# A product by Strassen's algorithm: seven block products for eight, with the block sums on GpSimd

## The chip, the cores and the metric

The kernel runs on one core of a Trainium2 chip. The metric is device time in microseconds (us), the median of several runs; lower is better. The engines are named as in the profile: PE is TensorE's matmul, PEld its weight load (the stationary operand, which overlaps PE), DVE is VectorE, ACT is ScalarE, POOL is GpSimd, SP is the queue that issues the transfers. SBUF is the memory on the chip, PSUM the banks into which PE accumulates.

## The reference

The program is a retention layer, then a soft mixture of experts, then a gated feed-forward layer. The change concerns the last one, of which this is the reference:

```
n_tokens, d_model, d_ff = (3072, 512, 2048)
...
def _moe2_ref(x, w_in, w_out):
    h = x @ w_in
    g = h * (1.0 / (1.0 + np.exp(-1.702 * h)))
    return (g @ w_out).astype(np.float32)
```

Its input `x` comes out of the mixture as `c @ slot_out`, where `c` has 32 columns (slots). So `x @ w_in` is computed as `c @ (slot_out @ w_in)`, a matrix product over 32 slots instead of 512 features, and the large product that is left is `g @ w_out`: 3072 tokens by 2048 features by 512 outputs.

## The kernel before

Each engine has its own instruction list, written out by hand; semaphores connect them. Up to about 168 us the kernel computes the retention layer and the experts, and PE works against the transfers of the weights `w1` and `w2`. Then the feed-forward layer runs to the end.

`gst` (32 slots stacked four times) holds `slot_out @ w_in`, built in four quarters by `g_parts`, `g_sum`, `store_g_parts`, `store_g_high` and `stack_g`, the last two quarters while the first outputs already run. `cT` holds the slot weights of all tokens.

The tokens go in six blocks of `TB = 512`, and each block runs over `FT2 = 16` feature blocks of 128. One step `(t, f)` is: `hidden` multiplies `gst` and `cT` into one of two PSUM banks (one matmul of 128x512), two steps ahead of its use; ACT takes the sigmoid (`gate`), DVE multiplies it with the bank (`gated`, tile `gf`), ACT rounds that to fp32r (`gated_high`, tile `ghi`), DVE forms the remainder (`gated_low`, tile `glo`). `output` then multiplies by `w_out`, which is split in the same way into `whi` and `wlo`: for each of four groups of 128 tokens three matmuls of 128x512, high by high, high by low and low by high, into four PSUM banks that accumulate over the 16 feature blocks. In the first block each step also splits its own 128 rows of `w_out` (`split_hi` on ACT, `split_lo` on DVE). `store_out` copies the four banks, half on ACT and half on DVE, and SP sends them out.

POOL scales keys and queries in the retention layer and zeroes two tiles; in the feed-forward layer it has nothing to do.

Of the kernel before, what the change touches and what calls it, by code (L numbers as in the profile page):

```python
# [42 lines left out]
TB = 512  # L43
NTB = N // TB
JT = TB // P
EPS = 1e-9
GATE = 1.702
# [15 lines left out]
def build(nc, qkv, phi, w1, w2, w_in, w_out, decay, qtab_d, small_d, out):  # L63
    with ExitStack() as ctx:
# [11 lines left out]
        def sem(name):  # L76
# [56 lines left out]
        QF, HF = FT2 // 4, FT2 // 2  # L133
        wins = [at(f"win_{n}", [KT, 512], base + o) for n, o in
                enumerate((6 * SLOT, 6 * SLOT + SLOT // 2, 0, SLOT // 2))]
        w_at = (MISC, MISC + 8192, MISC + 24576, MISC + 32768)
        wraw = [at(f"wraw_{n}", [QF, D], o) for n, o in enumerate(w_at)]
        wlo = [at(f"wlo_{n}", [QF, D], o, F32R) for n, o in enumerate(w_at)]
        whi = [slot(f"whi_{n}", i, [2 * QF, D], F32R) for n, i in enumerate((2, 3))]


        ghi = at("ghi", [4, TB], base + 4 * SLOT, F32R)
        glo = at("glo", [4, TB], base + 4 * SLOT + SLOT // 2, F32R)
        sg = at("sg", [2, TB], base + 5 * SLOT)
        gf = at("gf", [2, TB], base + 5 * SLOT + 4096)
        ot = at("ot", [JT, D], base + 5 * SLOT + 8192)
# [19 lines left out]
        wout_in = [sem(f"wout_in{n}") for n in range(4)]  # L166
# [71 lines left out]
        def _(sp):  # L238
# [83 lines left out]
            sp.dma_start(wins[0][:], w_in[0]).then_inc(win_in[0], 16)  # L322
            sp.wait_ge(w2_done, 2)
            sp.dma_start(wraw[0][:], w_out[0]).then_inc(wout_in[0], 16)
            for n in range(1, 4):
                if n == 2:
                    sp.wait_ge(cT_done, TILES // 4)
                sp.dma_start(wins[n][:], w_in[n]).then_inc(win_in[n], 16)
                sp.dma_start(wraw[n][:], w_out[n]).then_inc(wout_in[n], 16)

            with sp.Fori(0, NTB) as t:
                for j in range(JT):
                    sp.wait_ge(ot_ready[j % 2], 2 * t + j // 2 + 1)
                    sp.dma_start(out[t * JT + j], ot[:, j, :]).then_inc(out_sent, 16)
# [3 lines left out]
        def _(pool):  # L338
# [36 lines left out]
            nc.gpsimd.memset(hT[0][:], 0.0).then_inc(hT_zeroed, 1)  # L375

        @block.tensor
        def _(pe):
# [221 lines left out]
            def g_parts(n):  # L600

                pe.wait_ge(win_in[n], 16)
                for k in range(KT):
                    last = pe.matmul(bank[32 * k:32 * k + 32, 2, :], sloutT[:, k, :], wins[n][:, k, :],  # L604
                                     start=True, stop=True)
                last.then_inc(gpart_done, 1)

            def g_sum(n):

                pe.wait_ge(gpart_stored, n + 1)  # L610
                pe.matmul(bank[:, 3, :], i44, gpart[:], start=True, stop=True).then_inc(g_done, 1)  # L611

            def hidden(t, f):
                v = t * FT2 + f
                if needed(v - 1):
                    pe.wait_ge(gf_ready, v - 1)
                pe.matmul(bank[:, f % 2, :], gst[:, P * f:P * f + P], cT[:, bass.ts(t, TB)],  # L619
                          start=True, stop=True).then_inc(h2_done, 1)  # L620

            def output(t, f):

                v = t * FT2 + f
                first = isinstance(v, int) and v == 0
                lo = wlo[f // QF][:, f % QF, :]
                hi = whi[f // HF][:, f % HF, :]
                parts = ((ghi, hi), (ghi, lo), (glo, hi))
                pe.wait_ge(ghi_ready, v + 1)
                if not first:  # L630
                    pe.wait_ge(glo_ready, v + 1)

                order = [(j, i) for i in range(3) for j in range(JT)] if first else \
                        [(j, i) for j in range(JT) for i in range(3)]
                for j, i in order:
                    if first and i == 1 and j == 0:
                        pe.wait_ge(wlo_ready, 1)
                    if first and i == 2 and j == 0:
                        pe.wait_ge(glo_ready, 1)
                    if f == 0 and i == 0 and needed(2 * t - 1 + j // 2):  # L640
                        pe.wait_ge(ot_ready[j % 2], 2 * t - 1 + j // 2)
                    left, right = parts[i]
                    last = pe.matmul(bank[:, 4 + j, :], left[:, f % 4, P * j:P * j + P], right,  # L643
                                     start=(f == 0 and i == 0), stop=(f == FT2 - 1 and i == 2))
                    if f == FT2 - 1 and i == 2:
                        last.then_inc(out_done, 1)
# [4 lines left out]
            g_sum(0)  # L651
            turn_c(4)
            turn_c(5)
            pe.wait_ge(g_stored, 1)
            hidden(0, 0)
            hidden(0, 1)
            g_parts(1)
            pe.wait_ge(cT_stored, TILES // 4)

            def token_block(t):  # L660
                first = isinstance(t, int) and t == 0
                for f in range(FT2):
                    if f + 2 < FT2:
                        if first and (f + 2) % 4 == 0:
                            pe.wait_ge(g_stored, (f + 2) // 4 + 1)
                        hidden(t, f + 2)
                    elif not isinstance(t, int) or t < NTB - 1:
                        hidden(t + 1, f + 2 - FT2)
                    if first and f in (0, 5, 9):
                        g_sum(f // 4 + 1)  # L670
                    if first and f in (3, 7):
                        g_parts(f // 4 + 2)
                    if first and f > 0:
                        pe.wait_ge(wlo_ready, f + 1)
                    output(t, f)

            token_block(0)
            with pe.Fori(1, NTB - 1) as t:
                token_block(t)
            token_block(NTB - 1)  # L680

        @block.scalar
        def _(act):
# [62 lines left out]
            nc.scalar.activation(col[:, 5:6], ident[:, 0:1], ACT.Sigmoid)  # L746
# [5 lines left out]
            def store_g_high(n):  # L752
                act.wait_ge(g_done, n + 1)
                copy(gst[:, 512 * n:512 * n + 512], bank[:, 3, :]).then_inc(g_high, 1)

            def split_hi(f):

                if f % QF == 0:
                    act.wait_ge(wout_in[f // QF], 16)
                copy(whi[f // HF][:, f % HF, :], wraw[f // QF][:, f % QF, :]).then_inc(whi_ready, 1)  # L760

            def store_g_parts(n):
                act.wait_ge(gpart_done, n + 1)
                if n > 0:
                    act.wait_ge(g_done, n)
                copy(gpart[:], bank[:, 2, :]).then_inc(gpart_stored, 1)

            def gate(t, f):
                v = t * FT2 + f
                act.wait_ge(h2_done, v + 1)  # L770
                nc.scalar.activation(sg[:, f % 2, :], bank[:, f % 2, :], ACT.Sigmoid, scale=GATE).then_inc(sg_ready, 1)  # L771

            def gated_high(t, f):
                act.wait_ge(gf_ready, t * FT2 + f + 1)
                copy(ghi[:, f % 4, :], gf[:, f % 2, :]).then_inc(ghi_ready, 1)

            def store_out(t):
                if needed(64 * t):
                    act.wait_ge(out_sent, 64 * t)
                for j in (0, 2):  # L780
                    act.wait_ge(out_done, 4 * t + j + 1)
                    copy(ot[:, j, :], bank[:, 4 + j, :]).then_inc(ot_ready[0], 1)
# [5 lines left out]
            store_g_high(0)  # L788
            store_cT(4)
            store_cT(5)  # L790
            act.wait_ge(w2_done, E)
            for f in range(FT2):
                gate(0, f)
                split_hi(f)
                if f in (0, 5, 9):
                    store_g_parts(f // 4 + 1)
                gated_high(0, f)
                if f in (1, 6, 10):
                    store_g_high(f // 4 + 1)
            with act.Fori(1, NTB) as t:  # L800
                for f in range(FT2):
                    gate(t, f)
                    gated_high(t, f)
                    if f == 1:
                        store_out(t - 1)
# [241 lines left out]
```

## Time and profile before

| what | value |
|---|---|
| median of 3 runs | 464.61 us (463.74 to 465.34) |
| profiled execution | 464.29 us, span 462.4 us |
| PE busy | 451.8 us, 98% of the span |
| DVE, ACT, POOL busy | 49%, 40%, 11% |
| granted TensorE clock, mean | 0.996 |

The span runs from the first to the last instruction of the profiled execution; its own time is 1.9 us longer, for what lies around it. Busy shares are means over the whole program; POOL's 11% lie before the feed-forward layer.

### The profile page before, as it was taken

The page shows a single profiled execution, that of the slowest core. Times are in us where ns is not written, and L with a number is a line of the kernel's source. Part 1 is how long each engine was busy: PE and PEld are TensorE (multiplying, and loading weights), DVE is VectorE, ACT ScalarE, POOL GpSimd, SP SyncE. Part 2 cuts the span into 40 slices and gives each one's busy share as a digit, 9 for nine tenths or more (in the row PEclk, how much of TensorE's full clock was granted, in tenths as well). Part 3 has the DMA queues.
Part 4 walks back from the last instruction along what each step waited for, and adds up shares of the span by engine and source line. Part 5 has one row for each costly group of instructions (what it writes and reads, how often), then busy time and mean ns, then how long its engine had stood idle before and what let it go on. Part 6 is the DMA issues. An engine that isn't in the chain of part 4 may idle for free.

```text
span 462.4 us, 8435 instructions
## 1 busy us (share of the span) xinstructions
PE 451.8 (98%) x3358; PEld 359.1 (78%) x3358; DVE 225.2 (49%) x399; ACT 184.6 (40%) x342; POOL 49.5 (11%) x52
## 2 busy tenths in 40 slices
PE   6999999999899999999999999999999999999997
PEld 6898889898743257778888888888888888888885
DVE  1554736565371047666544454445444544454442
ACT  1223333333212076655544454444444444454442
POOL 2535425253010000000000000000000000000000
PEclk9999999999999999999999999999999999999999
DMA  8999999999989995000200020002000200020002
GB/s 300 309 410 394 407 369 414 401 373 403 341 303 390 426 378 220 1 0 0 93 0 2 0 91 0 0 0 91 0 0 0 91 0 0 0 91 1 0 1 91
DMA packets 17453, 73.88 MB, mean 160 GB/s; under 512 B 1936, under 2 KB 2192, under 8 KB 12944
## 3 DMA queue, kind: packets, MB, share of 16 engines
q1 hardware_dynamic: 17136, 72.69, 40.7%
q10 hardware_dynamic: 288, 0.77, 0.5%
q8 instruction: 22, 0.36, 0.3%
q14 instruction: 7, 0.06, 0.0%
HBM read 67.16 MB, written 6.29 MB: 159 GB/s over the span
## 4 chain that ended last, share of the span: by engine, by line
PE 96%; DMA 2%; ACT 1%; DVE 0%; issue 0%; SPq 0%; ACTq 0%
PE bank L643 57%; PE bank L386 6%; PE bank L411 5%; PE bank L619 5%; PE bank L398 4%; PE bank L549 3%; PE bank L579 3%; PE bank L436 3%; PE bank L427 2%; PE bank L445 2%; DMA ring<-in_qkv_dram 2%; PE bank L514 1%; PE bank L456 1%; PE bank L611 1%; PE bank L451 1%; PE bank L604 1%
## 5 line engine op out<-in xcount | busy, mean ns | idle before, releaser
L643 PE MATMUL bank<-whi,ghi 128*128 128x512 f32 x384 | 151.0, 394 | 0.0
L643 PE MATMUL bank<-whi,glo 128*128 128x512 f32 x384 | 149.0, 389 | 0.0
L643 PE MATMUL bank<-wlo,ghi 128*128 128x512 f32 x384 | 149.0, 389 | 0.0
L962 DVE TENSOR_TENSOR gf<-bank,sg 128x512 f32<-128x512 f32 x96 | 66.3, 691 | 67.5 <-ACT sg L771 67.2
L969 DVE TENSOR_TENSOR glo<-gf,ghi 128x512 fp32r<-128x512 f32 x96 | 66.5, 693 | 64.9 <-ACT ghi L688 64.9
L771 ACT ACTIVATE sg<-bank 128x512 f32<-128x512 f32 x96 | 57.3, 597 | 80.3 <-PE bank L619 80.3
L688 ACT ACTIVATE ghi<-gf 128x512 fp32r<-128x512 f32 x96 | 60.8, 633 | 66.9 <-DVE gf L962 66.9
L643 PEld LDWEIGHTS bank<-whi,ghi 128*128 128x128 f32 x384 | 72.1, 188 | 18.7 <-issue 2.4
L643 PEld LDWEIGHTS bank<-wlo,ghi 128*128 128x128 f32 x384 | 72.1, 188 | 15.2 <-issue 0.5
L643 PEld LDWEIGHTS bank<-whi,glo 128*128 128x128 f32 x384 | 72.1, 188 | 15.1
L817 DVE TENSOR_TENSOR probs<-bank,dmask 128x512 f32<-128x512 f32 x48 | 30.9, 686 | 29.6 <-PE bank L386 29.6
L619 PE MATMUL bank<-cT,gst 128*128 (+1 forms) x96 | 37.4, 391 | 0.9 <-DVE gst L950 0.5
L386 PE MATMUL bank<-ring 64*128 64x128 f32 x384 | 28.8, 291 | 2.7 <-DMA ring<-in_qkv_dram 2.7
L688 ACT ACTIVATE x<-bank 128x512 f32<-128x512 f32 x24 | 14.3, 598 | 42.7 <-PE bank L436 42.7
L362 POOL TENSOR_TENSOR qd<-ring,qtab 128x512 f32<-128x512 f32 x20 | 25.6, 1279 | 41.8 <-PE bank L386 38.4
L386 PEld LDWEIGHTS bank<-ring 64*128 64x128 f32 x384 | 24.1, 193 | 7.4 <-issue 4.2
L829 DVE TENSOR_TENSOR state<-bank,small 64x256 f32<-64x256 f32 x40 | 16.9, 422 | 24.0 <-PE bank L427 23.3
L411 PE MATMUL bank<-probs,ring 128*64 128x128 f32 x384 | 26.9, 284 | 0.0
L353 POOL TENSOR_TENSOR kd<-ring,small 128x512 f32<-128x512 f32 x20 | 20.9, 1045 | 23.4 <-DMA ring<-in_qkv_dram 16.8
L398 PE MATMUL bank<-qd,state 128*128 128x128 f32 x160 | 22.4, 283 | 0.7 <-issue 0.7
L688 ACT ACTIVATE xT<-bank 128x512 f32<-128x512 f32 x24 | 14.3, 597 | 21.8 <-PE bank L411 21.8
L619 PEld LDWEIGHTS bank<-cT,gst 128*128 128x128 f32 x96 | 17.9, 188 | 5.6 <-issue 1.2
(99 smaller groups left out, 312.4 us busy)
## 6 DMA issues: line engine op xcount, KB each, us to landing
ring<-in_qkv_dram SPq DMA_DIRECT2D x44, 512.0 KB, 7.2
w1a<-in_w_dram SPq DMA_DIRECT2D x16, 1024.0 KB, 9.2
w<-in_w_dram SPq DMA_DIRECT2D x11, 1024.0 KB, 9.8
out_dram<-ot SPq DMA_DIRECT2D x24, 256.0 KB, 2.1
w<-in_w_dram SPq DMA_DIRECT2D x10, 512.0 KB, 7.6
win<-in_w_in_dram SPq DMA_DIRECT2D x4, 1024.0 KB, 13.4
wraw<-in_w_out_dram SPq DMA_DIRECT2D x4, 1024.0 KB, 13.3
ring<-in_qkv_dram SPq DMA_DIRECT2D x4, 256.0 KB, 7.2
```

Of the source, the lines that this page charges most:

```text
L353: nc.gpsimd.tensor_tensor(kd[:, (5 * b + c) % 2, :].rearrange("p (h d) -> p h d", h=H), k.rearrange("p (h d) -> p h d", h=H), ktab[:, c, : ...
L362: nc.gpsimd.tensor_tensor(qd[:, g % 2], qT, qtab[:], ALU.mult).then_inc(qd_ready, 1)
L386: last = pe.matmul(heads(j)[:, p, :], kT[64 * j:64 * j + 64, p, :], qT[64 * j:64 * j + 64, p, :], start=True, stop=True)
L398: pe.matmul(ps_y[:, p, :], state[:, p, :], qd[:, g % 2, p, :], start=(p == 0), stop=False, skip_group_check=True)
L411: last = pe.matmul(ps_y[64 * j:64 * j + 64, p, :], v[:, 64 * h:64 * h + 64], probs[:, g % 2, j, p, :], start=(c == 0 and p == 0), stop=(p ...
L619: pe.matmul(bank[:, f % 2, :], gst[:, P * f:P * f + P], cT[:, bass.ts(t, TB)], start=True, stop=True).then_inc(h2_done, 1)
L643: last = pe.matmul(bank[:, 4 + j, :], left[:, f % 4, P * j:P * j + P], right, start=(f == 0 and i == 0), stop=(f == FT2 - 1 and i == 2))
L688: return nc.scalar.activation(dst, src, ACT.Copy)
L771: nc.scalar.activation(sg[:, f % 2, :], bank[:, f % 2, :], ACT.Sigmoid, scale=GATE).then_inc(sg_ready, 1)
L817: nc.vector.tensor_tensor(probs[:, g % 2, j], heads(j), dmask[:, j], ALU.mult).then_inc(probs_ready, 1)
L962: nc.vector.tensor_tensor(gf[:, f % 2, :], bank[:, f % 2, :], sg[:, f % 2, :], ALU.mult).then_inc(gf_ready, 1)
L969: nc.vector.tensor_tensor(glo[:, f % 4, :], gf[:, f % 2, :], ghi[:, f % 4, :].bitcast(F32), ALU.subtract).then_inc(glo_ready, 1)
```

## The change

`g @ w_out` is done by Strassen's algorithm in Winograd's form. A step now takes 256 tokens and two feature blocks, `f` and `f + 8`: the gate has four blocks of 128x128 (tile `z`, places 0 to 3) and the weights four of 128x256 (tile `wraw[p]`, places 0 to 3; `p` is `f`). Four sums of gate blocks (places 4 to 7) and four of weight blocks are formed, seven pairs are multiplied instead of eight, each in three matmuls as before, now of 128x256, and the seven accumulated products are combined by seven additions at the end of each block of tokens. There are 12 blocks of 8 steps, 96 steps as before, written out without a loop.

- The gate is one ACT instruction (an approximated Gelu, which is `h * sigmoid(1.702 h)`), where a sigmoid on ACT and a multiplication on DVE were.
- POOL forms the four gate sums of every step (`gate_sums`, three instructions) and three of the four weight sums of each of the eight pieces of `w_out` (`weight_sums`, two instructions); DVE forms the fourth (`last_weight_sum`).
- The split of `w_out` covers seven blocks per piece, 128x1792, where it was 128x512 for each of 16 rows.
- The gate split is in two parts, `_a` for the three plain blocks and `_b` for the four sums. A step's `hidden` runs three steps ahead, into one PSUM bank, as two matmuls of 128x256.
- `w_out` comes in 16 transfers instead of 4, and the quarters of `w_in` in another order (`G_ORDER`).

```diff
-TB = 512
+TB = 256
 NTB = N // TB
+HP = FT2 // 2
+STEPS = NTB * HP
+HD = D // 2
+P1, P2, P3, P4, P5, P6, P7 = (0, 0), (2, 2), (6, 1), (1, 6), (3, 3), (5, 5), (4, 4)
+G_ORDER = (0, 2, 1, 3)
...
+            load_win(0)
+            load_wout(0)
+            load_win(1)
+            sp.wait_ge(w2_done, 1)
+            load_wout(1)
+            load_wout(2)
+            sp.wait_ge(w2_done, 8)
+            load_win(2)
+            load_wout(3)
+            sp.wait_ge(gpart_done, 1)
+            load_win(3)
+            for p in range(4, HP):
+                load_wout(p)
...
+            def weight_sums(p):
+
+                w = wraw[p]
+                pool.wait_ge(wout_in[p], 32)
+                nc.gpsimd.tensor_tensor(w[:, 4:6, :], w[:, 0:1, :].broadcast_to([P, 2, HD]), w[:, 1:3, :],
+                                        ALU.subtract).then_inc(t1_ready, 1)
+                pool.wait_ge(t1_ready, p + 1)
+                nc.gpsimd.tensor_tensor(w[:, 6, :], w[:, 2, :], w[:, 4, :], ALU.subtract).then_inc(t2_ready, 1)
+
+            def gate_sums(n):
+
+                a = z[n % 4]
+                pool.wait_ge(gated, n + 1)
+                nc.gpsimd.tensor_tensor(a[:, 4, :], a[:, 0, :], a[:, 2, :], ALU.add).then_inc(s1_ready, 1)
+                pool.wait_ge(s1_ready, n + 1)
+                nc.gpsimd.tensor_tensor(a[:, 5:7, :], a[:, 0:8:4, :], a[:, 1:2, :].broadcast_to([P, 2, P]),
+                                        ALU.subtract).then_inc(s2_ready, 1)
+                pool.wait_ge(s2_ready, n + 1)
+                nc.gpsimd.tensor_tensor(a[:, 7, :], a[:, 3, :], a[:, 6, :], ALU.subtract).then_inc(s4_ready, 1)
+
+            weight_sums(0)
+            weight_sums(1)
+            for n in range(STEPS):
+                gate_sums(n)
+                if n + 2 < HP:
+                    weight_sums(n + 2)
...
+            def hidden(n):
+                t, f = divmod(n, HP)
+                if n > 0:
+                    pe.wait_ge(gated, n)
+                for j in range(2):
+                    at_f = P * (f + HP * j)
+                    last = pe.matmul(bank[:, 0, TB * j:TB * j + TB], gst[:, at_f:at_f + P],
+                                     cT[:, TB * t:TB * t + TB], start=True, stop=True)
+                last.then_inc(h2_done, 1)
+
+            def product(n, which, to, opens, done=None):
+
+                t, f = divmod(n, HP)
+                a, b = which
+                parts = ((ghi[n % 4][:, a, :], whi[f][:, b, :]),
+                         (ghi[n % 4][:, a, :], wlo[f][:, 1 + b, :]),
+                         (glo[n % 4][:, 1 + a, :], whi[f][:, b, :]))
...
+            def product_step(n):
...
+                if f == 0 and t > 1:
+                    pe.wait_ge(out_ready[1], t - 1)
+                pe.wait_ge(ghi_a, n + 1)
+                pe.wait_ge(glo_a, n + 1)
+                if n < HP:
+                    pe.wait_ge(whi_ready, n + 1)
+                    pe.wait_ge(wlo_ready, n + 1)
...
+                product(n, P1, bank[:, 1 + s, low], True)
+                product(n, P2, bank[:, 1 + s, high], False, p12_done)
...
+                if n + 3 < STEPS and n != 1:
+                    hidden(n + 3)
+                pe.wait_ge(ghi_b, n + 1)
+                pe.wait_ge(glo_b, n + 1)
+                product(n, P6, bank[:, 2 + s, low], True)
...
+            for n in range(STEPS):
+                product_step(n)
...
+            def split_weights(p):
+
+                act.wait_ge(t4_ready, p + 1)
+                copy(whi[p][:], wraw[p][:, 1:8, :]).then_inc(whi_ready, 1)
+
+            def gate(n):
+                act.wait_ge(h2_done, n + 1)
+                nc.scalar.activation(z[n % 4][:, 0:4, :].rearrange("p a t -> p (a t)"), bank[:, 0, :],
+                                     ACT.Gelu_apprx_sigmoid).then_inc(gated, 1)
...
+                gate(n)
+                if n > 0:
+                    high_b(n - 1)
+                high_a(n)
...
+                if 0 < n < HP:
+                    split_weights(n)
...
+            def low_a(n):
+                dve.wait_ge(ghi_a, n + 1)
+                dve.wait_ge(s2_ready, n + 1)
+                dve.wait_ge(s4_ready, n + 1)
+                nc.vector.tensor_tensor(glo[n % 4][:, 1:4, :], z[n % 4][:, 1:4, :], ghi[n % 4][:, 0:3, :].bitcast(F32),
+                                        ALU.subtract).then_inc(glo_a, 1)
...
+                if n > 0:
+                    low_b(n - 1)
+                low_a(n)
+                if n + 1 < HP:
+                    last_weight_sum(n + 1)
...
+                if 0 < n < HP:
+                    split_weights(n)
...
+                if t > 0 and f == 2:
+                    combine(t - 1)
+                if t > 0 and f == 3:
+                    combine_rest(t - 1)
```

`combine` (three additions) and `combine_rest` (four) read the accumulated products from PSUM and two copies that ACT makes (`c1`, `c4`), and write the output tile `ot`; in the last block they run after the last step.

POOL's list, at the point where it ended before, first as it was (`kd` and `qd` are the scaled keys and queries, the memsets zero tiles of the expert stage):

```order
L353 TENSOR_TENSOR kd_52<-ring_50,small_71 128x512
L362 TENSOR_TENSOR qd_53<-ring_50,qtab_56 128x512
L373 MEMSET hT_high_59 128x1024
L375 MEMSET hT_low_58 128x1024
L64 UNCONDITIONAL_BRANCH
```

and as it is now, from the same memset on (`wraw_2` is the third piece of `w_out`, `z_0` the gate of step 0):

```order
L415 MEMSET hT_low_58 128x1024
L421 TENSOR_TENSOR wraw_0_103<-wraw_0_103 128x512
L424 TENSOR_TENSOR wraw_0_103<-wraw_0_103 128x256
L421 TENSOR_TENSOR wraw_1_104<-wraw_1_104 128x512
L424 TENSOR_TENSOR wraw_1_104<-wraw_1_104 128x256
L430 TENSOR_TENSOR z_0_127<-z_0_127 128x128
L432 TENSOR_TENSOR z_0_127<-z_0_127 128x256
L435 TENSOR_TENSOR z_0_127<-z_0_127 128x128
L421 TENSOR_TENSOR wraw_2_105<-wraw_2_105 128x512
L424 TENSOR_TENSOR wraw_2_105<-wraw_2_105 128x256
L430 TENSOR_TENSOR z_1_128<-z_1_128 128x128
```

Two pieces are summed ahead, then a gate and a piece alternate until all eight pieces are done; from step 6 on only the three gate instructions are left.

DVE's list in the first block, before (two steps):

```order
L962 TENSOR_TENSOR gf_117<-bank,sg_116 128x512
L955 TENSOR_TENSOR wlo_1_109<-wraw_1_105,whi_0_112 128x512
L969 TENSOR_TENSOR glo_115<-gf_117,ghi_114 128x512
L962 TENSOR_TENSOR gf_117<-bank,sg_116 128x512
L955 TENSOR_TENSOR wlo_2_110<-wraw_2_106,whi_1_113 128x512
```

and now, two steps of the first block:

```order
L1080 TENSOR_TENSOR glo_2_133<-z_2_129,ghi_2_137 128x512
L1075 TENSOR_TENSOR glo_3_134<-z_3_130,ghi_3_138 128x384
L1063 TENSOR_TENSOR wraw_4_107<-wraw_4_107 128x256
L1068 TENSOR_TENSOR wlo_3_114<-wraw_3_106,whi_3_122 128x1792
L1080 TENSOR_TENSOR glo_3_134<-z_3_130,ghi_3_138 128x512
L1075 TENSOR_TENSOR glo_0_131<-z_0_127,ghi_0_135 128x384
L1063 TENSOR_TENSOR wraw_5_108<-wraw_5_108 128x256
L1068 TENSOR_TENSOR wlo_4_115<-wraw_4_107,whi_4_123 128x1792
```

Where a step had one operation with a PSUM operand (`bank`) and two with both operands in SBUF, it now has four, all with both operands in SBUF, one of them 3.5 times as long.

PE's list in a step, before (the first triple of a step and what stands ahead of it):

```order
L619 MATMUL bank<-cT_66,gst_67 128x512
L643 MATMUL bank<-whi_0_112,ghi_114 128x512
L643 MATMUL bank<-wlo_0_108,ghi_114 128x512
L643 MATMUL bank<-whi_0_112,glo_115 128x512
L643 MATMUL bank<-whi_0_112,ghi_114 128x512
```

and now, in step 2, around its `hidden` matmuls:

```order
L701 MATMUL bank<-whi_2_121,ghi_2_137 128x256
L701 MATMUL bank<-wlo_2_113,ghi_2_137 128x256
L701 MATMUL bank<-whi_2_121,glo_2_133 128x256
L689 MATMUL bank<-cT_66,gst_67 128x256 x2
L701 MATMUL bank<-whi_2_121,ghi_2_137 128x256
L701 MATMUL bank<-wlo_2_113,ghi_2_137 128x256
L701 MATMUL bank<-whi_2_121,glo_2_133 128x256
```

A step had 13 matmuls of 512 columns (one `hidden`, four triples); it has 23 of 256 (two `hidden`, seven triples), each with its own weight load.

## Rows read from the trace of the kernel before

**Rows 1.** Profile page, part 1: busy us, share of the span, instructions.
```profile
PE 451.8 (98%) x3358; PEld 359.1 (78%) x3358; DVE 225.2 (49%) x399; ACT 184.6 (40%) x342; POOL 49.5 (11%) x52
```

**Rows 2.** Profile page, part 4, the chain that ended last, by engine.
```profile
PE 96%; DMA 2%; ACT 1%; DVE 0%; issue 0%; SPq 0%; ACTq 0%
```

**Rows 3.** Timeline of PE, one step of the loop: start us, us, engine, line.
```profile
302.65 0.39 PE L619 MATMUL bank<-cT,gst 128*128 x1
...
305.60 0.39 PE L619 MATMUL bank<-cT,gst 128*128 x1
```

**Rows 4.** Waits, 222 to 462 us: us in total, times, longest; PE's only row.
```profile
PEld bank L643 <- DVE ot L977: 1.4, 5, 0.3
```

**Rows 5.** Timeline, weight loads of 128 columns with little streaming behind each.
```profile
162.36 0.97 PEld L597 LDWEIGHTS bank<-small,slout 128*128 128x128 f32 x8
...
125.27 1.42 PEld L456 LDWEIGHTS bank<-small 128*128 128x128 f32 x12
```

**Rows 6.** Groups by line and shape: count | busy us, mean ns | idle before.
```profile
L597 PEld LDWEIGHTS bank<-small,slout 128*128 128x128 f32 x8 | 1.0, 191 | 0.0
...
L969 DVE TENSOR_TENSOR glo<-gf,ghi 128x512 fp32r<-128x512 f32 x96 | 66.5, 693 | 64.9 <-ACT ghi L688 64.9
L688 ACT ACTIVATE ghi<-gf 128x512 fp32r<-128x512 f32 x96 | 60.8, 633 | 66.9 <-DVE gf L962 66.9
L771 ACT ACTIVATE sg<-bank 128x512 f32<-128x512 f32 x96 | 57.3, 597 | 80.3 <-PE bank L619 80.3
...
L362 POOL TENSOR_TENSOR qd<-ring,qtab 128x512 f32<-128x512 f32 x20 | 25.6, 1279 | 41.8 <-PE bank L386 38.4 <-DMA qtab<-in_qtab_dram 3.4
...
L353 POOL TENSOR_TENSOR kd<-ring,small 128x512 f32<-128x512 f32 x20 | 20.9, 1045 | 23.4 <-DMA ring<-in_qkv_dram 16.8 <-DMA small<-in_small_dram 6.6
...
L688 ACT ACTIVATE lt<-bank 128x128 f32<-128x128 f32 x24 | 6.6, 277 | 9.7 <-PE bank L445 9.7
...
L928 DVE TENSOR_TENSOR cst<-cn,cst 128x768 f32<-128x768 f32 x1 | 1.0, 959 | 0.0
...
L340 POOL MEMSET acc<- 128x512 f32 x1 | 0.5, 526 | 0.0
...
L341 POOL MEMSET dsum<- 128x32 f32 x1 | 0.1, 127 | 0.0
```

**Rows 7.** Line 846: duration ns min/median/max; then the timeline around its longest.
```profile
L846 DVE TENSOR_TENSOR col<-col x4: 158/161/789, 47.5 to 124.3; 128x1 f32<-128x1 f32 x4
...
101.68 1.28 POOL L362 TENSOR_TENSOR qd<-ring,qtab 128x512 f32<-128x512 f32 x1 [2.32 <-PE bank L386]
102.27 0.68 DVE L817 TENSOR_TENSOR probs<-bank,dmask 128x512 f32<-128x512 f32 x1
...
102.92 1.04 POOL L353 TENSOR_TENSOR kd<-ring,small 128x512 f32<-128x512 f32 x1
...
103.18 0.79 DVE L846 TENSOR_TENSOR col<-col 128x1 f32<-128x1 f32 x1
```

**Rows 8.** Timeline at the loop's start and the end of its first block.
```profile
167.42 0.69 DVE L950 TENSOR_TENSOR gst<-bank,gst 64x512 fp32r<-64x512 f32 x1 [3.65 <-ACT gst L688]
...
171.18 1.48 PE L643 MATMUL bank<-whi,ghi 128*128 128x512 f32 x4
...
222.78 0.39 PE L619 MATMUL bank<-cT,gst 128*128 x1
```

**Rows 9.** Timeline of DVE, two multiplications back to back.
```profile
69.22 1.29 DVE L817 TENSOR_TENSOR probs<-bank,dmask 128x512 f32<-128x512 f32 x2 [0.62 <-PE bank L386]
```

**Rows 10.** Timeline of the end.
```profile
458.62 0.39 PE L643 MATMUL bank<-whi,glo 128*128 128x512 f32 x1
459.05 0.69 DVE L977 COPY ot<-bank 128x512 f32<-128x512 f32 x1 [0.60 <-PE bank L643]
```

**Rows 11.** Stretches: us, busy PE, PEld, DVE, ACT, POOL, clock, DMA share, GB/s.
```profile
0.00:10.00 10.00, 6.01 (x38) 5.53 (x40) 1.29 (x2) 1.28 (x1) 2.61 (x11) 0.99 0.79 284
...
180.00:182.00 2.00, 2.00 (x13) 0.76 (x12) 1.53 (x4) 1.53 (x4) 0.00 (x0) 1.00 0.05 20
```

More of the change, by code:

```diff
@@ L605, in g_parts @@
                                      start=True, stop=True)
                 last.then_inc(gpart_done, 1)
[L608 to L646, printed above, removed]
@@ new lines, in product @@
+            def product(n, which, to, opens, done=None):
[4 more added lines that the diff above has]
+                         (glo[n % 4][:, 1 + a, :], whi[f][:, b, :]))
+                for i, (left, right) in enumerate(parts):
+                    last = pe.matmul(to, left, right, start=(opens and f == 0 and i == 0),
+                                     stop=(f == HP - 1 and i == 2), skip_group_check=True)
+                if done is not None and f == HP - 1:
+                    last.then_inc(done, 1)
+                return last
@@ L651, in _ @@
             g_sum(0)
+            g_parts(1)
             turn_c(4)
+            g_sum(1)
             turn_c(5)
[L654 to L657, printed above, removed]
             pe.wait_ge(cT_stored, TILES // 4)
[L660 to L680, printed above, removed]
+            pe.wait_ge(g_stored, 2)
+            hidden(0)
+            hidden(1)
+            g_parts(2)
+            hidden(2)
+            g_sum(2)
+            for n in range(STEPS):
+                product_step(n)
         @block.scalar
@@ L768, in gate, with store_g_parts @@
[L768 to L782, printed above, removed]
+            def store_g_parts(i):
+                act.wait_ge(gpart_done, i + 1)
+                if i > 0:
+                    act.wait_ge(g_done, i)
+                copy(gpart[:], bank[:, (2, 6, 4, 6)[i], :]).then_inc(gpart_stored, 1)
@@ L986, in _, with stack_g @@
-            with dve.Fori(1, NTB) as t:
-                for f in range(FT2):
-                    gated(t, f)
-                    gated_low(t, f)
-                    if f == 1:
-                        store_out(t - 1)
-            store_out(NTB - 1)
+            def stack_g(i):
+                at_n = 512 * G_ORDER[i]
+                low = gst[64:128, at_n:at_n + 512]
+                dve.wait_ge(g_high, i + 1)
+                nc.vector.tensor_tensor(low, bank[64:128, (3, 1, 5, 4)[i], :], low.bitcast(F32),
+                                        ALU.subtract).then_inc(g_stored, 1)
@@ L995, in constants @@
+            low_b(STEPS - 1)
+            combine(NTB - 1)
+            combine_rest(NTB - 1)
 def constants():
```

261 lines of the change are left out of this document (166 added, 95 removed).

## Prediction, before the changed kernel ran

> **What bounds the kernel now.** I read the busy table first, then the chain that ended last, then one step of the feed-forward loop, then who waits in it. PE is busy for 98% of the span [rows 1] and makes up 96% of the chain [rows 2]; the reader is to see that both say the same. Busy alone would not settle it, since matmuls overlap, but the waits do: from 222 to 462 us the only row of PE or its weight loads is 1.4 us behind DVE's copies of the output [rows 4]. So in the loop the time is the matmul stream. From one `hidden` matmul to the next are 305.60 - 302.65 = 2.95 us [rows 3] for 13 matmuls: 227 ns for each 512 columns. The granted clock is at its upper level, 2.4 GHz (1.00 in [rows 11]), at which 512 columns are 213 ns; 13.6 ns per matmul are something else. The first product begins at 171.18 us, the last matmul ends at 458.62 + 0.39 = 459.0 [rows 8, 10].
>
> **PE's part of the change.** A step has 23 matmuls of 256 columns where it had 13 of 512, so 11.5 against 13 in columns. What one of 256 columns with its own weight load costs has no row. Below: half of 227 is 113.5 if everything scales, but eight weight loads of 128 columns with little streaming behind them take 0.97 us, the last of them 0.191 of it [rows 5, 6], so (0.97 - 0.19)/7 = 0.111 us is the pace of the loads, and twelve others give (1.42 - 0.19)/11 = 0.112. Above: if the 13.6 ns stay whole, 106.7 + 13.6 = 120.3 ns. I take the middle, 115.7 ns: 23 x 0.1157 = 2.66 us a step, between 2.55 and 2.77. The whole gain lies in 2.95 - 2.66 = 0.29 us a step.
>
> **What the other engines get.** Prices first [rows 6]. DVE subtracts 512 elements in 693 ns and 768 in 959, so 1.04 ns for one more: 0.43 us for 256, 0.56 for 384, 2.02 for 1792. ACT copies 512 in 633 ns, gates 512 in 597, and 128 in 277, so 0.83 ns for one more: 0.53 for 384, 1.70 for 1792. POOL needs 1279 ns for 512 with two full operands and 1045 where one repeats; for short ones there is no row: from below a share by length (0.26 for 128), from above no shrinking at all (1.28). Memsets of 32 and 512 elements (127 and 526 ns) leave 0.10 us that doesn't shrink; with it 128 take 0.39 and 256 take 0.69, which I use.
>
> So a step's gates cost POOL 0.39 + 0.69 + 0.39 = 1.47 us and DVE 0.56 + 0.69 = 1.25; a piece of `w_out` costs POOL 1.28 + 0.69 = 1.97 and DVE 0.43 + 2.02 = 2.45. ACT has 0.60 + 0.53 + 0.63 = 1.76 a step, and 1.70 more for a piece.
>
> **POOL and DVE at once.** The question is whether these two run side by side. Line 846 of DVE, one element per row with both operands in SBUF, takes 158 to 161 ns, and once 789: it starts at 103.18 while POOL's product of keys runs (102.92 to 103.96) and ends at 103.97 [rows 7]. The multiplication just ahead, with one operand in PSUM, lies beside POOL's at 101.68 and takes its usual 0.68. So DVE operations with two SBUF operands wait for POOL's, and those with PSUM don't. All of DVE's new work in the first block, and `low_a` and `low_b` of every step, has two. The delayed operation ended 0.01 us after POOL's record, though it takes 0.16 alone, so a change of hands overlaps by 0.15.
>
> The Trainium skill ("SBUF — State Buffer", Who interferes with whom) says that a VectorE instruction with two SBUF inputs contends with a GpSimd instruction that reads SBUF, and that whoever starts first holds the shared port for its whole instruction while the other fully blocks. The row agrees in kind, but shows 0.15 us of overlap. Taken word for word, without overlap, the rule gives the time of the third rival below, 478 us, instead of the 461 of the sum.
>
> **The first block.** A step with a piece needs the port for 1.47 + 1.25 + 1.97 + 2.45 = 7.14 us in nine instructions; with seven changes of hands that is 7.14 - 1.05 = 6.1 us, against 2.66 on PE. Eight pieces and eight steps: 8 x 6.1 = 48.7, less the sums of the first two pieces on POOL (3.9), which run while DVE only waits: 44.8 us. This work starts for DVE behind its `stack_g`, at 167.42 + 0.69 = 168.1 [rows 8]. In between lies a hole: `split_weights(0)` on ACT stands behind one more quarter of `gst` than before, some 2 us, and takes 1.70, so DVE gets it at about 171.9, 3.4 us after the last weight sum. 168.1 + 44.8 + 3.4 = 216.3 for the last split; step 7 then runs 2.7 us: 219. The holes while DVE waits for ACT's 1.70 us copies I put at 1: step 8 begins at 220. Before, the same outputs (half of the first block, which took 222.78 - 171.18 = 51.6 us with its own `w_out` work) were ready 23 us earlier: this is the price of the change.
>
> **The other 88 steps.** Port: 1.47 + 1.25, plus one eighth of the one `combine` operation with two SBUF operands, 0.05, makes 2.77 us, less four changes of hands, 0.6: 2.2 us, below PE's 2.66. DVE in all: 1.25 and seven additions of 0.43 per block, 0.38 a step; ACT 1.76 and two copies a block. All hidden under 2.66, because PE's operands are made three steps ahead. If that cover were gone, each would cost its excess over 2.66, 88 times. `hidden` with its single bank waits for the gate of the step before (0.6 us), issued a whole step earlier: hidden too; without that cover it would cost about 0.9 us a step. Waits that the change adds: PE's on `out_ready` (two blocks old by then), ACT's on `p4_done`, with `gate` and `high_b` queued behind it (about 0.3 us, a step and a half of cover). The 16 `w_out` transfers carry the same bytes; all had come by 182 us [rows 11], and POOL reaches the last piece only near 205. The one transfer that PE could meet is the third quarter of `w_in`, before step 0, which waits for longer on the split.
>
> **The end.** Behind the last matmul stand four dependent additions, 4 x 0.43 = 1.7 us, where one copy of 0.69 stood; then the transfer as before, from 459.74 to the span's end at 462.4, 2.7 us.
>
> **Sum.** 220 + 88 x 2.66 (234.2) + 0.3 (the last matmul's drain) + 1.7 + 2.7 = 458.9 us of span, and 1.9 around it: 460.8 us. The profiled execution is 0.3 us below the median of the runs, which I leave out. Against 464.6 that is 0.8% less; 0.3% is about what a measurement here can tell from no change.
>
> **Rivals.** *No exclusion*: POOL and DVE run side by side. A first-block step then costs its longest engine: DVE 3.70, less four overlaps of 0.08 between its own neighbours (two of 686 ns take 1.29 [rows 9]): 3.4; ACT and POOL the same. From a first product near 176 to 204 instead of 220: 444.8 us. For it: only one row shows the wait. Against it: that row ends to 10 ns with POOL's.
>
> *The pace is 120 ns.* The extra 13.6 ns belong to each matmul, not to its columns: 88 x (2.77 - 2.66) = 9.3 us more, 470. For it: nothing says that the excess scales. Against it: the pace of 0.111 includes full weight loads. At 111 ns the sum is 451. The sum meets the time before at 117.4 ns.
>
> *The port binds to the end* (the other side): hands change without overlap, or POOL's short operations have a larger fixed part. At 2.77 us a step the port sets all 88: 243.8, and the first block loses its 8.4 us of overlap: step 8 at 228, in all 478 us. It decides from the point where the port's work in a step passes 2.66, that is 0.5 us above my sum. For it: POOL's short operations have no row. Against it: the 0.15 of overlap.
>
> *Weight loads in the open*: a load of 191 ns that can't overlap the matmul ahead, 23 x 0.19 = 4.4 us a step, above 600 us. The eight loads in 0.97 us speak against it.
>
> The clock is a risk of small size: PE is busy for 2.7 of 6.1 us in the first block, and no row shows the loop so idle. In the first 10 us, PE is busy for 6.0 at a clock of 0.99 [rows 11]. At the lower level a step would take 5.3 us, still under 6.1; only step 7 and what follows it would pay, some 3 us.
>
> **How the numbers follow.** Forecast 0.46 (451 to 466 as the pace runs), no exclusion 0.19 (436 to 454), pace of 120 ns 0.18 (466 to 472), port to the end 0.15 (470 to 485), weight loads 0.02. The predicted time is the forecast's, 460.8. The range leaves out half of the no-exclusion case's faster side and the upper part of the port's: 444 to 475. Faster by over 0.3% is below 463.2: most of the forecast (0.39) and all of no exclusion, 0.58; within 0.3%: 0.08; slower: 0.34.
>
> **What would show it.** In the first block, DVE and POOL rows that end with each other and steps of about 6 us on PE, waiting for `wlo`; right if step 8 begins near 220, no exclusion if near 204. After it, matmuls 0.111 to 0.120 apart and PE without waits; a PE that waits for `glo` in each step would say that the port binds. DVE's 128x1792 near 2.0 us, POOL's 128x128 near 0.39. The prediction is wrong if the pace lies outside its two ends, or if POOL's operations are paid again somewhere that I took for hidden.

## The result, and the profile after

The changed kernel takes 471.19 us (median of 4 runs, 470.83 to 471.77) against 464.18 of the kernel before beside it (463.46 to 465.34): a ratio of 1.015, with an interval of 1.0125 to 1.0175. It is slower, where the forecast was 460.8. The profiled execution takes 470.83 us, with a span of 469.0.

The busy table of its page [rows 1]:

```profile
PE 441.5 (94%) x4318; PEld 395.8 (84%) x4318; DVE 264.7 (56%) x471; ACT 222.7 (47%) x442; POOL 277.2 (59%) x356
```

The chain that ended last, by engine [rows 2]:

```profile
PE 81%; POOL 8%; DMA 6%; DVE 2%; ACT 1%; issue 1%; SPq 0%; DVEq 0%
```

PE is busy for 10 us less than before, in a span that is 7 us longer: matmul time was saved and more idle time was added. POOL has come into the chain with 8%, some 38 us; DMA has gone from 2 to 6% by one transfer of 19.3 us, a quarter of `w_in`, behind which PE stood idle for at most 1.1 us. The stretches (us, then busy PE, PEld, DVE, ACT, POOL, granted clock, DMA share, GB/s) say where PE's idle time lies:

```profile
180.00:190.00 10.00, 7.02 (x48) 4.89 (x40) 9.45 (x8) 6.60 (x11) 9.61 (x10) 0.92 0.01 4
190.00:200.00 10.00, 6.79 (x43) 6.62 (x44) 9.48 (x8) 5.45 (x8) 9.69 (x8) 0.83 0.00 0
200.00:210.00 10.00, 4.86 (x30) 4.39 (x29) 9.54 (x8) 5.56 (x7) 9.61 (x9) 0.78 0.01 2
210.00:220.00 10.00, 8.98 (x51) 8.57 (x52) 9.55 (x9) 5.26 (x9) 7.63 (x9) 0.71 0.00 0
220.00:240.00 20.00, 20.00 (x169) 20.00 (x168) 15.36 (x24) 12.03 (x25) 16.88 (x23) 1.00 0.08 28
```

From 180 us on DVE looks busy for 95% of the time (until 220) and POOL for 96% (until 210), and PE waits for them; from 220 on PE is busy without a gap. Both halves of that are read more closely below. One step of the first block on POOL and on DVE (start us, us):

```profile
195.89 2.39 POOL L432 TENSOR_TENSOR z<-z 128x256 f32<-128x256 f32 x1
198.36 0.79 POOL L435 TENSOR_TENSOR z<-z 128x128 f32<-128x128 f32 x1
199.11 1.29 POOL L421 TENSOR_TENSOR wraw<-wraw 128x512 f32<-128x512 f32 x1
200.48 0.92 POOL L424 TENSOR_TENSOR wraw<-wraw 128x256 f32<-128x256 f32 x1
201.36 0.63 POOL L430 TENSOR_TENSOR z<-z 128x128 f32<-128x128 f32 x1
...
195.42 2.28 DVE L1068 TENSOR_TENSOR wlo<-wraw,whi 128x1792 fp32r<-128x1792 f32 x1
197.62 1.21 DVE L1080 TENSOR_TENSOR glo<-z,ghi 128x512 fp32r<-128x512 f32 x1
199.28 1.53 DVE L1075 TENSOR_TENSOR glo<-z,ghi 128x384 fp32r<-128x384 f32 x1 [0.46 <-POOL z L435]
200.74 0.94 DVE L1063 TENSOR_TENSOR wraw<-wraw 128x256 f32<-128x256 f32 x1
```

These are durations of instructions that stand still for part of their time, and a reader should not take them for work. POOL's 128x256 sum, 0.74 us where it runs alone, begins while DVE's split runs and ends 0.6 us after it. `low_a` (128x384, 0.56 alone) begins while POOL's weight sum runs and ends 0.4 after that. The two take turns, as the row of [rows 7] had said.

And one step of the rest on PE, from `hidden` to `hidden`:

```profile
300.56 0.40 PE L689 MATMUL bank<-cT,gst 128*128 128x256 f32 x2
300.80 0.28 PE L701 MATMUL bank<-whi,ghi 128*128 128x256 f32 x1
300.92 0.28 PE L701 MATMUL bank<-wlo,ghi 128*128 128x256 f32 x1
301.04 0.28 PE L701 MATMUL bank<-whi,glo 128*128 128x256 f32 x1
...
303.32 0.28 PE L689 MATMUL bank<-cT,gst 128*128 128x256 f32 x1
```

303.32 - 300.56 = 2.76 us for 23 matmuls: 0.120 us each [rows 3: 2.95 us for 13]. No row of PE stands among the waits from 222 us to the end. The first product of step 8 and the last product of all:

```profile
222.20 0.28 PE L701 MATMUL bank<-whi,ghi 128*128 128x256 f32 x1
...
464.24 0.28 PE L701 MATMUL bank<-whi,glo 128*128 128x256 f32 x1
```

### The profile page after: what moved, and what is told of

Same layout as the page of the kernel before. It is cut to its first block, busy times and chain, and to the rows that moved or that the text cites. A ratio compares the mean times of both kernels' runs of the same rounds, so it can differ in the third digit from the quotient of the medians.

```text
span 469.0 us, 10615 instructions
## 1 busy us (share of the span) xinstructions
PE 441.5 (94%) x4318; PEld 395.8 (84%) x4318; DVE 264.7 (56%) x471; ACT 222.7 (47%) x442; POOL 277.2 (59%) x356
## 4 chain that ended last, share of the span: by engine, by line
PE 81%; POOL 8%; DMA 6%; DVE 2%; ACT 1%; issue 1%; SPq 0%; DVEq 0%
PE bank L701 48%; PE bank L453 5%; PE bank L478 5%; PE bank L689 4%; PE bank L465 4%; DMA win<-in_w_in_dram 4%; PE bank L616 3%; POOL z L432 3%; PE bank L503 3%; PE bank L494 2%; POOL wraw L421 2%; PE bank L512 2%; DMA ring<-in_qkv_dram 2%; POOL z L435 1%; PE bank L581 1%; POOL wraw L424 1%
## 5 line engine op out<-in xcount | busy, mean ns | idle before, releaser
L701 PE MATMUL bank<-whi,ghi 128*128 128x256 f32 x672 | 193.1, 287 | 7.7 <-DVE wlo L1068 7.6
L701 PE MATMUL bank<-wlo,ghi 128*128 128x256 f32 x672 | 192.3, 286 | 0.0
L701 PE MATMUL bank<-whi,glo 128*128 128x256 f32 x672 | 192.3, 286 | 0.0
L701 PEld LDWEIGHTS bank<-whi,ghi 128*128 128x128 f32 x672 | 131.2, 195 | 10.7 <-issue 9.6
L701 PEld LDWEIGHTS bank<-wlo,ghi 128*128 128x128 f32 x672 | 131.2, 195 | 0.0
L432 POOL TENSOR_TENSOR z<-z 128x256 f32<-128x256 f32 x96 | 106.8, 1113 | 7.5
L1075 DVE TENSOR_TENSOR glo<-z,ghi 128x384 fp32r<-128x384 f32 x96 | 63.4, 660 | 84.8 <-POOL z L435 84.8
L772 ACT ACTIVATE ghi<-z 128x384 fp32r<-128x384 f32 x192 | 99.8, 569 | 9.5 <-POOL z L435 9.3
L430 POOL TENSOR_TENSOR z<-z 128x128 f32<-128x128 f32 x96 | 53.4, 557 | 49.4 <-ACT z L854 48.4
L1080 DVE TENSOR_TENSOR glo<-z,ghi 128x512 fp32r<-128x512 f32 x96 | 73.8, 768 | 15.2 <-ACT ghi L772 14.9
L435 POOL TENSOR_TENSOR z<-z 128x128 f32<-128x128 f32 x96 | 49.7, 517 | 7.5
```

The source lines that it names most:

```text
L430: nc.gpsimd.tensor_tensor(a[:, 4, :], a[:, 0, :], a[:, 2, :], ALU.add).then_inc(s1_ready, 1)
L432: nc.gpsimd.tensor_tensor(a[:, 5:7, :], a[:, 0:8:4, :], a[:, 1:2, :].broadcast_to([P, 2, P]), ALU.subtract).then_inc(s2_ready, 1)
L435: nc.gpsimd.tensor_tensor(a[:, 7, :], a[:, 3, :], a[:, 6, :], ALU.subtract).then_inc(s4_ready, 1)
L701: last = pe.matmul(to, left, right, start=(opens and f == 0 and i == 0), stop=(f == HP - 1 and i == 2), skip_group_check=True)
L772: return nc.scalar.activation(dst, src, ACT.Copy)
L1075: nc.vector.tensor_tensor(glo[n % 4][:, 1:4, :], z[n % 4][:, 1:4, :], ghi[n % 4][:, 0:3, :].bitcast(F32), ALU.subtract).then_inc(glo_a, 1)
```

## The experiments

**Does the first block wait for the turns of POOL and DVE?** In the first run (e1) DVE's operations of the first block take one operand from a PSUM bank that nothing else uses by then. To free that bank, the last quarter of `gst` is built in bank 4 instead of 6, with one wait more on DVE:

```
+            free = bank[:, 6, 0:HD]
-  wlo[p][:, 1:8, :], wraw[p][:, 1:8, :], whi[p][:].bitcast(F32)
+  wlo[p][:, 1:8, :], free.unsqueeze(1).broadcast_to([P, 7, HD]), whi[p][:].bitcast(F32)
   (glo of steps 0 to 7 and the last weight sum of pieces 1 to 7 in the same way)
-                to = bank[:, (2, 6, 4, 6)[i], :]
+                to = bank[:, (2, 6, 4, 4)[i], :]
```

> In the first block DVE's four operations read one operand from a free PSUM bank instead of the second one in SBUF (the remainders glo and wlo and the last weight sum of that block are then taken from wrong values; the number and size of the instructions stay; only the last weight sum of piece 0 is as before). Theory, exclusion on SBUF: DVE no longer stands in line with POOL, so a first-block step falls from 6.2 us to its longest engine, 3.4 to 3.9 us, and step 8 begins between 202 and 207 us instead of 222.2; the steps behind it stay at 2.76 us, so 452 to 456 us in all. Rival, no exclusion (the long POOL and DVE rows have another cause, such as the wait for ACT's copies): steps of 6.0 to 6.2 us and 471 us in all.

It took 458.56 us (one run). The `hidden` matmuls that stand in steps 3, 4 and 8 of the changed kernel, then those in steps 3, 4, 5 and 8 of this run:

```profile
198.99 0.40 PE L689 MATMUL bank<-cT,gst 128*128 128x256 f32 x2
205.17 0.40 PE L689 MATMUL bank<-cT,gst 128*128 128x256 f32 x2
...
222.92 0.40 PE L689 MATMUL bank<-cT,gst 128*128 128x256 f32 x2
```
```profile
193.73 0.42 PE L689 MATMUL bank<-cT,gst 128*128 128x256 f32 x2
197.59 0.40 PE L689 MATMUL bank<-cT,gst 128*128 128x256 f32 x2
201.43 0.40 PE L689 MATMUL bank<-cT,gst 128*128 128x256 f32 x2
...
210.65 0.40 PE L689 MATMUL bank<-cT,gst 128*128 128x256 f32 x2
```

A step falls from 6.18 us to 3.84, which shows the exclusion. Sizes and number of DVE's operations are the same, and the subtraction costs no less for its operand in PSUM: the split of 128x1792 takes 2.02 us here, and 2.03 in the changed kernel where DVE has its turn first (at 172.17 us). The `hidden` matmul of step 8 stands at 210.65 instead of 222.92, so step 8 begins 12.3 us earlier, at 209.9, which is 3 to 8 us later than expected: step 0, in which the last quarter of `gst` is built, takes 7.9 us, hardly less than the 8.4 of the changed kernel, while steps 1 to 7 take 2.8 to 3.9. The Trainium skill ("SBUF — State Buffer", Who interferes with whom) says that a VectorE instruction with at most one SBUF input, outside its two-port modes, doesn't contend with GpSimd; this run agrees, by the 2.3 us that a step lost.

**What sets the pace of 0.120?** Three runs (e2, e3 and e5, in the order of the sizes below) change the size of the product's matmuls, from the second step of each block on:

```
-  last = pe.matmul(to, left, right, ...)
+  cols, outs = (P, HD) if f == 0 else (64, 256)  |  (128, 128)  |  (64, 128)
+  last = pe.matmul(to[0:cols, 0:outs], left[:, 0:cols], right[:, 0:outs], ...)
```

> From the second step of each block on, each product's stationary operand has 64 columns instead of 128 (half of the output rows get only the first step's products). Theory, fixed excess: the 13.3 ns belong to each matmul whatever the weight load costs, so matmuls of 256 columns stay 0.120 us apart. Rival, weight loads set the pace: with half the columns to load, they fall towards the 0.107 us of the columns alone, 0.107 to 0.113.

> From the second step of each block on, each product streams 128 columns instead of 256 (half of the output columns get only the first step's products). Theory, fixed excess: 53.3 + 13.3 = 0.067 us from one matmul to the next inside a triple. Rival, weight loads set the pace: 0.110 to 0.120 as with 256. The PE time of a step falls to 0.24 + 21 x 0.067 = 1.6 us by the first, so another engine must set the later steps: if POOL and DVE exclude each other, 1.63 of POOL + 1.25 of DVE less four changes of hands of 0.15 = 2.2 to 2.4 us a step; if they do not, ACT's 1.7 to 1.8 us.

> From the second step of each block on, each product has 64 stationary columns and streams 128 (a quarter of the outputs gets all products, the rest only those of the first step). After the runs with half the stationary columns (0.1138 us apart) and half the streamed ones (0.111), the theory is: the pace is a swap of weights that grows with the stationary columns (13.3 ns for 128, 7.1 for 64) plus the longer of the streaming and the next weight load. If the load too grows with the columns (0.098 us for 128, 0.049 for 64), streaming leads and the matmuls are 53.3 + 7.1 = 0.060 us apart; if the load takes the same time for any number of columns, 0.098 + 0.007 = 0.105 us. Rival, a fixed cost in each matmul that is neither: 0.111 as with half the streamed columns.

They took 460.67, 462.3 and 435.06 us, one run each; the readings are those within their traces. One row at each end of a run of equal matmuls in e2, e3 and e5:

```profile
300.18 0.28 PE L702 MATMUL bank<-whi,ghi 128*64 128x256 f32 x1
...
302.45 0.28 PE L702 MATMUL bank<-whi,glo 128*64 128x256 f32 x1
```
```profile
299.73 0.28 PE L702 MATMUL bank<-wlo,ghi 128*128 128x128 f32 x1
...
301.18 0.27 PE L702 MATMUL bank<-whi,glo 128*128 128x128 f32 x1
```
```profile
301.42 0.22 PE L702 MATMUL bank<-wlo,ghi 128*64 128x128 f32 x1
...
301.95 0.22 PE L702 MATMUL bank<-wlo,ghi 128*64 128x128 f32 x1
```

There are 20, 13 and 9 intervals between them. With the two paces known already:

| stationary columns | streamed columns | us from one to the next | streaming alone at 2.4 GHz |
|---|---|---|---|
| 128 | 512 | 0.227 | 0.213 |
| 128 | 256 | 0.120 | 0.107 |
| 64 | 256 | 0.1135 | 0.107 |
| 128 | 128 | 0.1115 | 0.053 |
| 64 | 128 | 0.059 | 0.053 |

The fixed excess is refuted by both of the first two: it would have given 0.120 with 64 stationary columns and 0.067 with 128 streamed ones. The rival's numbers came out, 0.1135 a little above its 0.113, but as the whole story it doesn't hold: loads alone would not let 256 streamed columns cost more than 128. What fits all five rows, with a load time and two remainders to choose, is: the longer of streaming and weight load, plus a remainder that goes by the stationary columns, some 13 ns for 128 and 6 to 7 for 64. 128 columns load in at most 0.111 us; half of them are loaded in at most 0.059, as e5 expected of a load that grows with its columns. The Trainium skill ("TensorE: Matmul & The Clock Gate", LDWEIGHTS) says that the load's time goes by the columns; e5 against e3 agrees, 0.059 us against 0.111.

In e3 a step takes 2.58 us, which PE sets, so the question of what sets a shorter one falls to e5. There PE has some 1.5 us of work a step, and another engine sets it; POOL's operations and one of DVE's from 300 to 360 us (count | busy us, mean ns | idle before):

```profile
L432 POOL TENSOR_TENSOR z<-z 128x256 f32<-128x256 f32 x26 | 25.0, 960 | 2.0
L435 POOL TENSOR_TENSOR z<-z 128x128 f32<-128x128 f32 x26 | 17.9, 690 | 2.0
L430 POOL TENSOR_TENSOR z<-z 128x128 f32<-128x128 f32 x26 | 15.2, 583 | 0.0
...
L1081 DVE TENSOR_TENSOR glo<-z,ghi 128x512 fp32r<-128x512 f32 x26 | 27.1, 1042 | 0.0
```

26 steps in 60 us are 2.31 us a step, with POOL never idle for long. That is the price of the turns, which the forecast had put at 2.2 and below PE's.

**Narrow matmuls without Strassen.** In e6 each product matmul of the kernel before is done as two:

```
+  for h in range(2):
+      half = slice(256 * h, 256 * h + 256)
-  last = pe.matmul(bank[:, 4 + j, :], left[:, f % 4, P * j:P * j + P], right, ...)
+      last = pe.matmul(bank[:, 4 + j, half], left[:, f % 4, P * j:P * j + P], right[:, half], ...)
```

> The kernel before, with each product matmul of 512 columns as two of 256 with the same stationary operand and nothing else changed. If the pace of 0.120 us is what any fp32r matmul of 256 columns with its own weight load takes here, a step takes 24 x 0.120 + 0.227 = 3.11 us instead of 2.95; the first block hides it (3.22 us a step, set by DVE and ACT), the other 80 steps pay 80 x 0.16 = 12.6 us: 476 to 478 us. Rival, the pace belongs to Strassen's operands and their places in SBUF or to POOL's work beside it, and 256 columns cost half of 512: 464 to 466.

479.82 us, a ratio of 1.0323 (1.0307 to 1.0339). Its step:

```profile
301.80 0.40 PE L619 MATMUL bank<-cT,gst 128*128 x1
304.92 0.40 PE L619 MATMUL bank<-cT,gst 128*128 x1
```

3.12 us, where [rows 3] had 2.95: 24 x 0.120 + 0.227 = 3.11. The pace is that of narrow matmuls wherever they stand, not of Strassen's operands or of POOL beside them. That the first block would hide it was wrong: the 14 steps there from the third `hidden` matmul to the 17th take 48.70 us (172.24 to 220.94) where the kernel before takes 46.65 (170.24 to 216.89), 0.15 more for each. So 96 steps pay, not 80, which is the 15.3 us that the runs show.

**A first block without Strassen.** In e4, block 0 is done as plain fp32 products straight from the gate and from `w_out`; POOL sums all eight pieces ahead, ACT and DVE split them meanwhile:

```
+  def plain_step(n):
+      for i in range(2):
+          for j in range(2):
+              pe.matmul(bank[:, 2 + j, :], z[n % 4][:, 2 * i + j, :], wraw[n][:, 2 * i:2 * i + 2, :] (as 512), ...)
...
-  for n in range(STEPS): product_step(n)
+  for n in range(HP): plain_step(n)
+  for n in range(HP, STEPS): product_step(n)
```

> The first block of 256 tokens is done without Strassen: eight steps of four fp32 matmuls of 128x512 straight from the gate and from w_out, no gate sums, no split; the weight sums run ahead on POOL and the weight splits on ACT and DVE beside it; Strassen from step 8 on. Theory (the first block is bound by the port, which this takes out of it; fp32 matmuls of 512 columns take two passes of 0.435 us each): 4 x 2 x 0.435 + 0.24 = 3.7 us a step, step 8 near 201 instead of 222, then 88 x 2.76 = 243, in all 449 to 454 us, faster than both. Rival: the weight sums and splits only move, and delay step 8 or the steps behind it by as much: 465 to 471.

463.69 us (461.69 to 466.0), a ratio of 0.9981 (0.9963 to 0.9999): far from what was expected. A plain step takes 3.67 us, as it should, but the first product begins at 177.39 as in the changed kernel, and step 8 at 209.68; the 201 of the expectation can't be had from there (177.4 + 8 x 3.67 = 206.8 at best). And behind it, in step 11 (with a row of DVE):

```profile
219.85 0.40 PE L687 MATMUL bank<-cT,gst 128*128 128x256 f32 x2
220.37 1.29 DVE L1101 COPY ot<-bank 128x512 f32<-128x512 f32 x2
222.56 0.36 PE L699 MATMUL bank<-whi,ghi 128*128 128x256 f32 x1 [2.31 <-DVE glo L1094]
...
224.06 0.41 PE L699 MATMUL bank<-wlo,ghi 128*128 128x256 f32 x1
224.28 0.41 PE L699 MATMUL bank<-whi,glo 128*128 128x256 f32 x1
```

DVE's last four splits stood among the gates of steps 8 to 11, and its two copies of the plain outputs (1.29 us) right ahead of the `glo` that PE waited 2.31 us for. From 223.5 to 226.8 us the matmuls are 0.213 us apart, at the lower level of the clock (0.50 from 224 to 226).

Two more runs move that work, the copies to step 14 in both. In e7 the plain steps take their feature blocks from one quarter of `gst` at a time; in e8 in an order that also frees the pieces of `w_out` early, and DVE splits them there:

```
   first feature blocks of steps 0 to 7 (e7: each with the next one; e8: the pairs as they stand)
+  PLAIN = (0, 2, 8, 10, 4, 6, 12, 14)
+  PLAIN = ((0, 1), (2, 3), (8, 9), (10, 11), (4, 12), (5, 13), (6, 14), (7, 15))
   DVE's splits of pieces 0 to 7 stand ahead of the gates of step
+  e7: 8, 8, 8, 8, 11, 12, 13, 14
+  e8: 8, 8, 8, 8, 8, 9, 10, 13
```

> The plain first block again, but its eight steps take two feature blocks of one quarter each (0 and 1, 2 and 3, 8 and 9, ...), so that the first needs one quarter of gst instead of two; quarters 1 to 3 are built between the steps; the weight splits on DVE stand two to five steps later, where PE's operands are made ahead. Theory: the first product begins near 171 instead of 177.4, a step takes 3.67 us as measured and the pieces of gst 4 us between them, step 8 begins at 204 to 206 instead of 209.7; without the 4.8 us that step 11 and the low clock behind it lost, 205 + 88 x 2.76 + 4.5 = 452.4 of span, 452 to 457 us in all. Rival: the splits collide with the gates' work wherever they stand, and the stall of some 5 us moves to another step: 458 to 462.

> As e7, but the plain block takes the feature blocks in the order (0, 1), (2, 3), (8, 9), (10, 11), (4, 12), (5, 13), (6, 14), (7, 15), so that DVE may split seven of the eight pieces of w_out before Strassen's steps begin, and one in them instead of four. In e7, four steps with a split took 3.7 to 4.1 us each instead of 2.76 and put the steps behind them 3.6 us back, with POOL's gate sums waiting for DVE's splits. Theory: the collision goes with the splits, into a block in which PE takes 3.67 us a step: 455.2 - 3.6 + (0 to 1) = 451.6 to 452.6 of span, 453 to 455 us in all. Rival: gates and splits collide in the plain block instead, since steps 5 to 7 need the port for the sums of steps 8 to 10 too (4.06 us a step against 3.67): nothing is won, 455.5 to 457.

e7 took 456.3 us, a ratio of 0.9823 (0.9807 to 0.984); e8 453.08, a ratio of 0.9752 (0.9739 to 0.9765). Both lie where their theories had them. In e7 DVE's splits and POOL's sums stand in each other's way (POOL's sum below takes 0.46 us alone), and a step takes the 4.07 us from one split to the next:

```profile
211.67 2.56 DVE L1081 TENSOR_TENSOR wlo<-wraw,whi 128x1792 fp32r<-128x1792 f32 x1
...
215.74 2.56 DVE L1081 TENSOR_TENSOR wlo<-wraw,whi 128x1792 fp32r<-128x1792 f32 x1
216.49 2.12 POOL L436 TENSOR_TENSOR z<-z 128x128 f32<-128x128 f32 x1
...
219.81 2.55 DVE L1081 TENSOR_TENSOR wlo<-wraw,whi 128x1792 fp32r<-128x1792 f32 x1
```

In e8 PE doesn't wait for them. Its first product begins at 169.59 us, step 8 at 203.74, and between and behind these PE is busy throughout, at the upper level of the clock:

```profile
170.00:206.00 36.00, 36.00 (x120) 17.28 (x119) 22.17 (x20) 24.19 (x29) 21.04 (x22) 1.00 0.25 97
206.00:446.00 240.00, 239.89 (x1999) 239.72 (x1999) 146.35 (x248) 139.19 (x277) 178.94 (x256) 1.00 0.07 25
```

So with the first block's price gone the change does win, 2.5%: 88 steps are 88 x (2.95 - 2.76) = 16.7 us shorter, and what is left of the first block and the longer end take a net 5.4 of them. Against the changed kernel step 8 begins 18.5 us earlier, and only 10.5 of these come from shorter steps (34.2 us for the eight instead of 44.6). The other 8.0 are the earlier start: two neighbouring feature blocks need one quarter of `gst`, where a Strassen step with `f` and `f + 8` needs two. In e4, whose plain steps still take such pairs, the first product begins at 177.39.

## Why the prediction was wrong

**The step that failed is PE's pace**, "I take the middle, 115.7 ns: 23 x 0.1157 = 2.66 us a step". It measured 0.120 us and 2.76 a step, within 0.3 ns of the upper bound, 120.3, that the text had worked out and priced as the rival "The pace is 120 ns" (470 us; it came to 470.8 in the profiled execution). From the first product of step 8 to 0.12 us behind the start of the last one are 464.36 - 222.20 = 242.2 us instead of 234.2: 8.0 of the 10.1 us by which the span was missed. These are 2018 matmuls at 0.120 us; the sum counted 2024, though the last three steps have no `hidden`, which hides 0.7 us of the miss. By the prediction's own sum the gain was gone near 117.4 ns, so this term alone set the sign.

The middle was no reading of the rows, but an average of two that don't speak of the same thing. The 0.111 of [rows 5] is the pace where the load takes longer than the streaming; e3 finds the same 0.1115 with 128 streamed columns. Here 256 columns stream for 0.107 us; the loads, which allow a pace of 0.111, don't set the 0.120, and what is paid is the remainder of 13 ns on top of the streaming, as with 512 columns [rows 3]. "The pace of 0.111 includes full weight loads" was true, and was no argument against 0.120. e6 shows that it costs the same without Strassen.

**The first block** went as forecast in kind. POOL and DVE exclude each other (e1), steps 3 and 4 take 6.18 us each for 6.1, and PE waits for `wlo`, five times with 7.6 us in all. Its longest wait there is another, which the prediction didn't have:

```profile
192.17 0.79 PE L689 MATMUL bank<-cT,gst 128*128 128x256 f32 x2 [3.40 <-DVE gst L1056]
```

The last quarter of `gst` comes late because its `stack_g` stands in DVE's list behind a split and two remainders of gates. The chain that ended last doesn't run through it: from 172.7 to 211.6 us it stays on POOL. Step 8 begins at 222.2 instead of 220. POOL's short operations would make up 8 x 0.18 = 1.4 us of that, as an estimate: they take 0.46 us for 128 columns and 0.73 for 256 where they run alone, not 0.39 and 0.69, so 1.65 us for a gate instead of 1.47. The two `stack_g` of 0.69 that stand in DVE's list there were not counted either; how the 2.2 us divide was not tried.

**The clock** fell, as the text allowed for with some 3 us: the granted share is 0.71 from 210 to 220 us, after 10 us in which PE was busy for 4.86, a part of that stretch at 1.2 GHz (256 columns in 0.213 us) and the rest at 2.4. But I find no such price. Before step 7 PE waits 0.71 us for `wlo`, until 219.37, and by then the clock is back at its upper level (1.00 from 216 to 220 us). And in e2, with 0.83 from 210 to 220 us, the `hidden` matmul of step 7 stands at 220.58, against 220.52.

**Where nothing was to be paid, nothing was**: from step 8 on PE never waits, for `glo`, `ghi`, `out_ready` or `hidden`. The rival *port to the end* decides at 2.66 by the forecast and at 2.76 in fact; e5 puts the turns at 2.31 us a step, so the margin of about 0.5 was right. *No exclusion* is refuted by e1, *weight loads in the open* by 0.120. The end took 469.0 - 464.36 = 4.6 us for the 4.7 of the sum.

## What to carry to other kernels

An algorithm that saves multiplications by smaller blocks has to be priced by the measured pace of the smaller matmul: two of 256 columns cost 0.240 us where one of 512 costs 0.227, which took 7/8 to 0.925 before anything else was paid. Where two bounds rest on different limits (here a load and a stream), ask which limit holds at the size in question, and don't take their middle. Work that is done once per weight but must be finished before a pipeline can start (here sums and splits on two engines that take turns) is worth keeping off the first block altogether: here that, with the earlier start that plain steps allow, took the time from 471.2 to 453.1 us, more than the shorter steps bring.

## What the runs showed of the hardware that was not expected

The remainder of 13 ns is gone at the lower level of the clock: there matmuls of 256 columns are 0.213 us apart (in the changed kernel from 211 to 215 us, where the granted clock is 0.50), which is their streaming at 1.2 GHz and no more. In e3, products of 128 streamed columns are 0.213 us apart there too (granted clock 0.50 from 207.0 to 208.8 us):

```profile
206.91 0.41 PE L702 MATMUL bank<-whi,glo 128*128 128x128 f32 x1
207.12 0.41 PE L702 MATMUL bank<-whi,ghi 128*128 128x128 f32 x1
...
208.83 0.41 PE L702 MATMUL bank<-whi,glo 128*128 128x128 f32 x1
```

So the pace that loads of 128 columns set, 0.111 us at 2.4 GHz, is 0.213 at 1.2: it slows down with the clock, and equals there the time for which 256 columns stream. What the remainder is, and why it vanishes, stays open.
